# A gated attention and feed-forward kernel: the last batch cut into blocks of 512, 512, 512, 512, 512, 320 and 256 columns

## The chip, the cores and the metric

The kernel runs on one core of one Trainium2 chip. The metric is the device time of one execution in microseconds (us). A run gives that time; a profiled execution also gives its span, from the first to the last instruction, and a trace of every instruction.

## The reference, cut to what matters

```
u, v: [4, 3136, 256]    z: [4, 3136, 64]    w_in: [256, 1024]    conv_w: [3, 1024]    w_out: [1024, 256]
attn = relu(z @ z.T / 3136) ** 2            # per batch, 3136 x 3136
x    = u * (attn @ v)                       # [4, 3136, 256]
h    = relu(x @ w_in)                       # [4, 3136, 1024]
conv = sum over k of conv_w[k] * h shifted by k - 1 along the sequence, zeros outside
y    = (h * sigmoid(conv)) @ w_out          # [4, 3136, 256]
```

## The kernel before

Each batch is cut along its sequence into seven blocks of 448 query columns, 28 blocks in all. All values are float32, and every product of matrices is made of three matmuls on a high and a low part (`hi*lo`, `hi*hi`, `lo*hi`). ScalarE (ACT) makes the high part by a rounding copy, and VectorE (DVE) makes the low part by a subtraction.

For block `n` the keys are taken in 13 steps `p` of a pair of 128-key tiles (the last step is a single tile). TensorE works in an order written out by hand: `attend(n, p, False)`, then the pieces of the feed-forward that are due (`middle`), then `scores` of the step three further on, then `attend(n, p, True)`, then the rest of a due down-projection (`end`). In `scores`, `attend`, `up_half` and `down_half` each matmul uses 64 rows of the array and is issued beside one on the other 64 rows. In what follows such a pair of half matmuls, or one matmul on all 128 rows, is called a **slot**. A block costs 147 slots of `attend`, 37.5 of `scores`, 48 of the up-projection and 48 of the down-projection, 280.5 together; their number doesn't depend on the width of the block.

Per step ACT runs `relu_scores` (two tiles from PSUM bank pair `ps_s`) and `round_attn`; DVE runs `multiply` (which squares the relu) and `split_attn`. `ps_s` holds one pair of tiles, so `scores` waits for the `multiply` of the pair before.

The feed-forward of block `m` (four pairs `F` of 128 channels) runs during the attention of block `m + 1` and the first steps of `m + 2`, at the steps that the tables `UP_FIRST` to `COPY_Y_AT` give: `up_half`, `relu_h`, `first_tap` on ACT, `convolve` and `convolve_last` on DVE, `gate` (ACT), `apply_gate` (DVE), `round_gated` (ACT), `split_gated` (DVE), `down_half`. Each engine's queue is strictly in the order of its own program. All pairs share `g_sb` (two buffers), and one `g_hi` and `g_lo`, so `round_gated` waits for the down-projection of the pair before.

After the 13 steps of block 27 there is no attention left. The down-projections of pairs 2 and 3 of block 26 are still to come, and the whole feed-forward of block 27 runs alone, in the order of `START_ALONE` and `STAGE_ALONE`: `up` for each of eight tiles, `down` for each pair, on all 128 rows. It starts with `gate_by_u` (`x_sb`, line 627), `round_x`, `split_x`. At the end `copy_y` copies `ps_y` and one DMA stores it.

Of the kernel before, what the change touches and what calls it, by code (L numbers as in the profile page):

```python
# [15 lines left out]
BLOCK = 448  # L16
HALO = TAPS // 2
HWIDE = HALO * 2 + BLOCK + HALO * 2
GWIDE = BLOCK + 2 * HALO
GPITCH = 512  # L20
PER_BATCH = SEQ // BLOCK
BLOCKS = BATCHES * PER_BATCH
# [17 lines left out]
assert SEQ % BLOCK == 0 and SEQ - (TILES - 1) * P == QK == HALF and TILES % 2 == 1 and VTILES == 2 and TAPS == 3  # L40
# [43 lines left out]
UP_FIRST = {1: 0, 4: 1, 7: 2, 10: 3}  # L84
UP_SECOND = {2: 0, 5: 1, 8: 2, 11: 3}
TAP0_AT = {3: 0, 6: 1, 9: 2, 12: 3}
TAP1_AT = {3: 0, 6: 1, 9: 2, 14: 3}
TAP2_AT = {5: 0, 8: 1, 9: 2, 15: 3}
GATE_AT = {6: 0, 9: 1, 10: 2, 16: 3}
ROUND_G_AT = {7: 0, 10: 1, 14: 2, 17: 3}  # L90
DOWN_AT = {9: 0, 12: 1, 16: 2, 19: 3}
COPY_Y_AT = 20
LONGEST = 21
WINDOW_AT = 3

START_ALONE = (2, 6, 10, 14)
STAGE_ALONE = {"relu": 2, "tap0": 2, "tap1": 3, "tap2": 4, "gate": 4, "gated": 7, "round": 7, "split": 9, "down": 11}
STEPS_ALONE = START_ALONE[FP - 1] + STAGE_ALONE["down"] + 1


def up_alone(f):
    return START_ALONE[f // 2] + f % 2


def tile_alone(f, stage):
    return up_alone(f) + STAGE_ALONE[stage]


def pair_alone(F, stage):
    return START_ALONE[F] + STAGE_ALONE[stage]  # L110


def program(nc, z_win, z_all, v_all, u_win, w_all, conv_w, out):
    with ExitStack() as ctx:
# [12 lines left out]
        z_mv = sb("z_mv", [P, 2, 2, BLOCK], F32R)  # L127
        z_raw = sb("z_raw", [P, BLOCK])
# [7 lines left out]
        attn = sb("attn", [P, 3, 2, BLOCK])  # L136
        attn_hi = shifted("attn_hi", 6, BLOCK)
        attn_lo = shifted("attn_lo", 6, BLOCK)

        u_sb = sb("u_sb", [P, CM, BLOCK])  # L140
        x_sb = sb("x_sb", [P, CM, BLOCK])
        x_hi = shifted("x_hi", CM, BLOCK)
        x_lo = shifted("x_lo", CM, BLOCK)
        h_sb = sb("h_sb", [P, FT, HWIDE])
        g_sb = sb("g_sb", [P, 2, 2, GWIDE])
        g_hi = shifted("g_hi", 2, GPITCH)
        g_lo = shifted("g_lo", 2, GPITCH)
        y_sb = sb("y_sb", [P, CM, GWIDE])
# [42 lines left out]
        y_ready = sem("y_ready")  # L191

# [6 lines left out]
        def outputs(m):  # L199
            return GWIDE if closes(m) else BLOCK  # L200

# [23 lines left out]
        def due(n, p, table):  # L225

            return [(m, table[s]) for m, s in in_flight(n, p) if m < BLOCKS - 1 and s in table]

# [13 lines left out]
        def _(sp):  # L242
# [11 lines left out]
            def load_block(n):  # L254
# [8 lines left out]
                sp.dma_start(u_sb[:, :, :], u_win[n]).then_inc(u_loaded, 16)  # L263

                if n + 1 < BLOCKS:
                    sp.wait_ge(z_split, n + 1)
                    sp.dma_start(z_raw[:, :], z_win[n + 1]).then_inc(z_loaded, 16)
# [16 lines left out]
            sp.dma_start(z_raw[:, :], z_win[0]).then_inc(z_loaded, 16)  # L284
# [8 lines left out]
            store(BLOCKS - 1)  # L293
            sp.wait_ge(y_stored, BLOCKS * 16)
# [3 lines left out]
        def _(pe):  # L298
            mm = nc.tensor.matmul

            def scores(n, p):
# [9 lines left out]
                for k, (w, z) in enumerate(((z_hi, 1), (z_lo, 0), (z_hi, 0))):  # L311
                    for e in members(p):
                        rows = (UPPER, LOWER)[e]
                        done = mm(ps_s[:, e, 0:BLOCK], w[rows, at:at + P], z_mv[rows, n % 2, z, :],  # L314
                                  start=k == 0, stop=k == 2)
                        if k == 2:
                            done.then_inc(scores_ready, 1)

            def attend(n, p, second):
# [9 lines left out]
                for e in members(p):  # L329
                    j = 2 * p + e  # L330
                    for k, (v, a) in enumerate(((v_hi, attn_lo), (v_hi, attn_hi), (v_lo, attn_hi))):
                        for rows, c in ((UPPER, turn), (LOWER, 1 - turn)):
                            done = mm(ps_av[:, c, 0:BLOCK], v[rows, j * MODEL + c * P:j * MODEL + (c + 1) * P],  # L333
                                      a[rows, 2 * slot(n, p) + e, :],
# [4 lines left out]
            def up_half(m, F, second):  # L339
# [11 lines left out]
                for c in range(CM):  # L351
                    for w, x in ((w_hi, x_hi), (w_hi, x_lo), (w_lo, x_hi)):
                        for rows, e in ((UPPER, turn), (LOWER, 1 - turn)):
                            at = c * FF + (2 * F + e) * P
                            done = mm(ps_h[:, e, 0:BLOCK], w[rows, at:at + P], x[rows, c, :],  # L355
# [5 lines left out]
            def down_half(m, F, second):  # L361
# [11 lines left out]
                turn = int(second)  # L373
                for e in range(2):
# [419 lines left out]
```

## Time and profile before

| | |
|---|---|
| median of 3 runs | 1629.54 us (1628.88 to 1630.14) |
| the profiled execution's own time | 1625.84 us |
| its span | 1624.1 us, granted clock 0.999 |
| TensorE matmul busy | 1596.8 us (98%) |
| TensorE weight load busy | 1555.1 us (96%) |
| VectorE busy | 1378.5 us (85%) |
| ScalarE busy | 1171.2 us (72%) |
| first instruction of `x_sb` of the last block | at 1578.43 us of the span |

Busy is the time in which an engine had at least one instruction under way. PE is TensorE's matmuls, PEld its weight loads. Matmuls are pipelined, so the duration of one is longer than the time from its start to the start of the next.

### The profile page before, as it was taken

What the parts mean: (1) busy time and instruction counts of PE and PEld (TensorE: products, weight loads), DVE (VectorE), ACT (ScalarE), POOL (GpSimd) and SP (SyncE); (2) the same over time, 40 slices, a digit from 0 to 9 for tenths busy, and PEclk for the clock granted to TensorE, in tenths of its full rate; (3) what the DMA queues carried; (4) which work ended last, traced back from release to release, by engine and by line L of the source; (5) the groups of instructions that cost most, each with busy time, mean ns of one, the idle gap of its engine ahead of it and who ended that gap; (6) DMA issues with size and microseconds to landing.
All of it is one profiled execution on the core that took longest, in us unless ns stands there. A gap on an engine that the chain in (4) does not pass through costs nothing.

```text
span 1624.1 us, 37637 instructions
## 1 busy us (share of the span) xinstructions
PE 1596.8 (98%) x15588; PEld 1555.1 (96%) x15588; DVE 1378.5 (85%) x1903; ACT 1171.2 (72%) x2010; POOL 35.8 (2%) x28
## 2 busy tenths in 40 slices
PE   7999999999999999999999999999999999999996
PEld 6999999999999999999999999999999999999995
DVE  6798888899988888889988888888998888888875
ACT  6776777777777677678776767767887776767765
POOL 5300000000000000000000000000000000000000
PEclk9999999999999999999999999999999999999999
DMA  4100000112000000011200000002110000000000
GB/s 140 56 18 13 18 30 30 51 39 69 16 19 29 30 13 19 30 51 53 59 29 13 19 30 13 30 18 68 53 42 30 13 30 18 30 13 18 24 13 23
DMA packets 26425, 53.16 MB, mean 33 GB/s; under 512 B 2704, under 2 KB 13456, under 8 KB 26256
## 3 DMA queue, kind: packets, MB, share of 16 engines
q1 hardware_dynamic: 26256, 50.76, 9.7%
q8 instruction: 124, 2.03, 0.5%
q14 instruction: 45, 0.37, 0.1%
HBM read 37.89 MB, written 12.85 MB: 31 GB/s over the span
## 4 chain that ended last, share of the span: by engine, by line
PE 93%; DVE 4%; ACT 2%; issue 1%; POOL 0%; DMA 0%; ACTq 0%; SPq 0%; DVEq 0%
PE ps_av L333 49%; PE ps_h L355 16%; PE ps_y L378 15%; PE ps_s L314 13%; DVE g_sb L650 1%; DVE attn_lo L619 1%; DVE attn L612 1%; DVE g_sb L642 0%; DVE g_lo L662 0%; DVE g_sb L656 0%; ACT attn_hi L486 0%; PE ps_y L408 0%; DVE x_sb L627 0%; ACT attn L477 0%; DVE v_lo L691 0%
## 5 line engine op out<-in xcount | busy, mean ns | idle before, releaser
L477 ACT ACTIVATE attn<-ps_s 128x448 f32<-128x448 f32 x700 | 344.6, 543 | 420.8 <-PE ps_s L314 420.7
L333 PE MATMUL ps_av<-attn_lo,v_hi 64*128 64x448 f32 x2744 | 625.5, 362 | 2.3 <-DVE x_sb L627 2.0
L333 PE MATMUL ps_av<-attn_hi,v_hi 64*128 64x448 f32 x2744 | 622.8, 361 | 0.0
L333 PE MATMUL ps_av<-attn_hi,v_lo 64*128 64x448 f32 x2744 | 621.5, 360 | 0.0
L612 DVE SCALAR_TENSOR_TENSOR attn<-ps_s,attn 128x448 f32<-128x448 f32 x700 | 405.0, 618 | 162.3 <-ACT attn L477 158.8
L619 DVE TENSOR_TENSOR attn_lo<-attn,attn_hi 128x896 fp32r<-128x896 f32 (+1 forms) x364 | 385.8, 1060 | 56.9 <-ACT attn_hi L486 31.3
L333 PEld LDWEIGHTS ps_av<-attn_lo,v_hi 64*128 64x128 f32 x2744 | 353.8, 184 | 14.5 <-issue 4.1
L333 PEld LDWEIGHTS ps_av<-attn_hi,v_lo 64*128 64x128 f32 x2744 | 354.9, 184 | 4.8
L333 PEld LDWEIGHTS ps_av<-attn_hi,v_hi 64*128 64x128 f32 x2744 | 355.0, 184 | 4.5
L486 ACT ACTIVATE attn_hi<-attn 128x896 fp32r<-128x896 f32 (+1 forms) x364 | 336.8, 925 | 0.0
L314 PE MATMUL ps_s<-z_mv,z_hi 64*128 64x448 f32 x1400 | 314.5, 364 | 9.6 <-DVE z_lo L691 5.8
L378 PE MATMUL ps_y<-g_hi,w_hi 64*128 64x448 f32 (+1 forms) x848 | 205.2, 362 | 0.1
L378 PE MATMUL ps_y<-g_hi,w_lo 64*128 64x448 f32 (+1 forms) x848 | 203.4, 361 | 0.0
L378 PE MATMUL ps_y<-g_lo,w_hi 64*128 64x448 f32 (+1 forms) x848 | 203.3, 360 | 0.0
L355 PE MATMUL ps_h<-x_hi,w_lo 64*128 64x448 f32 x864 | 195.5, 359 | 0.0
L355 PE MATMUL ps_h<-x_lo,w_hi 64*128 64x448 f32 x864 | 195.5, 359 | 0.0
L355 PE MATMUL ps_h<-x_hi,w_hi 64*128 64x448 f32 x864 | 194.8, 358 | 0.0
L314 PEld LDWEIGHTS ps_s<-z_mv,z_hi 64*128 64x128 f32 x1400 | 171.7, 185 | 15.1 <-DVE attn L612 5.8
L314 PE MATMUL ps_s<-z_mv,z_lo 64*128 64x448 f32 x700 | 173.6, 365 | 0.0
L642 DVE SCALAR_TENSOR_TENSOR g_sb<-h_sb,taps,g_sb 128x448 f32<-128x448 f32 (+1 forms) x224 | 144.3, 684 | 3.0 <-ACT g_sb L520 3.0
L650 DVE SCALAR_TENSOR_TENSOR g_sb<-h_sb,taps,g_sb 128x448 f32<-128x448 f32 (+1 forms) x224 | 142.8, 678 | 0.0
L520 ACT ACTIVATE g_sb<-h_sb,taps 128x448 f32<-128x448 f32 (+1 forms) x224 | 137.5, 664 | 0.2
(49 smaller groups left out, 1694.6 us busy)
## 6 DMA issues: line engine op xcount, KB each, us to landing
u_sb<-u_win SPq DMA_DIRECT2D x28, 448.0 KB, 3.3
raw<-v_all SPq DMA_DIRECT2D x48, 256.0 KB, 2.9
out<-y_sb SPq DMA_DIRECT2D x24, 448.0 KB, 3.3
z_raw<-z_win SPq DMA_DIRECT2D x28, 224.0 KB, 3.5
raw<-z_all SPq DMA_DIRECT2D x12, 256.0 KB, 3.8
raw<-w_all SPq DMA_DIRECT2D x8, 256.0 KB, 2.7
out<-y_sb SPq DMA_DIRECT2D x4, 450.0 KB, 2.6
raw<-v_all SPq DMA_DIRECT2D x4, 128.0 KB, 2.1
```

The lines of the kernel that those rows point to most:

```text
L314: done = mm(ps_s[:, e, 0:BLOCK], w[rows, at:at + P], z_mv[rows, n % 2, z, :], start=k == 0, stop=k == 2)
L333: done = mm(ps_av[:, c, 0:BLOCK], v[rows, j * MODEL + c * P:j * MODEL + (c + 1) * P], a[rows, 2 * slot(n, p) + e, :], start=p == 0 and not ...
L355: done = mm(ps_h[:, e, 0:BLOCK], w[rows, at:at + P], x[rows, c, :], start=k == 0 and not second, stop=k == 3 * CM - 1 and second)
L378: done = mm(ps_y[:, c, 0:outputs(m)], w[rows, at:at + P], g[rows, e, 0:outputs(m)], start=F == 0 and e == 0 and k == 0 and not second, sto ...
L477: act.activation(attn[:, slot(n, p), e, :], ps_s[:, e, 0:BLOCK], ACT.Relu, scale=1.0 / SEQ / SEQ).then_inc(relu_ready, 1)
L486: act.activation(attn_hi[:, at:at + k, :], attn[:, slot(n, p), 0:k, :], ACT.Copy).then_inc(attn_rounded, 1)
L520: act.activation(g_sb[:, f // 2 % 2, f % 2, 0:outputs(m)], h_sb[:, f, 0:outputs(m)], ACT.Copy, scale=taps[:, 0, f:f + 1]).then_inc(tap0_re ...
L612: dve.scalar_tensor_tensor(a, ps_s[:, e, 0:BLOCK], 0.0, a, ALU.max, ALU.mult).then_inc(attn_ready, 1)
L619: dve.tensor_tensor(attn_lo[:, at:at + k, :], attn[:, slot(n, p), 0:k, :], attn_hi[:, at:at + k, :].bitcast(F32), ALU.subtract).then_inc(a ...
L642: dve.scalar_tensor_tensor(g, h_sb[:, f, HALO:HALO + outputs(m)], taps[:, 1, f:f + 1], g, ALU.mult, ALU.add).then_inc(tap1_ready, 1)
L650: dve.scalar_tensor_tensor(g, h_sb[:, f, 2 * HALO:2 * HALO + outputs(m)], taps[:, 2, f:f + 1], g, ALU.mult, ALU.add).then_inc(conv_ready, 1)
```

## The change

- The blocks of batches 0 to 2 stay at 448. Those of batch 3 (blocks 21 to 27) are 512 columns five times, then 320, then 256. Their sum is 3136 as before. Every instruction that ran over `BLOCK` columns now runs over `WIDTHS[n]`.
- The feed-forward of block 26 follows a table of its own (`NARROW`): its down-projections are at steps 8, 10, 12 and 13, where before they were at 9, 12, 16 and 19. Its parts `g_hi` and `g_lo` lie in parts of `v_hi` and `v_lo` that the last block's attention has done with, one place for each pair, so `round_gated` waits for `attn_used` in place of `down_done`.
- The feed-forward of block 27 alone runs in 8 steps (`ALONE`) in place of 26. `up` writes to banks `ps_h`, `ps_s`, `ps_av`, `ps_h`; `down` writes to `ps_s`. Pairs 0 to 2 are gated in the buffers of `attn`, pair 3 in `g_sb`; high and low parts lie in `v_hi` and `v_lo`, one place for each pair. `carry_h` of block 27 has a second small copy, which writes the zeros behind the shorter block.
- During block 27 ACT does `relu_h` ahead of `relu_scores` (`relu_pairs`), where elsewhere it is behind.
- The last `down` does column half 0 of the output first (c outside e). ACT copies half 0, DVE copies half 1, and each is stored by a DMA of its own.

```diff
-BLOCK = 448
+EVEN, TAPER = (448,) * 7, (512,) * 5 + (320, 256)
+WIDTHS = EVEN * 3 + TAPER
...
+NARROW = {
+    "up first": {1: 0, 3: 1, 5: 2, 7: 3},
+    "up second": {2: 0, 4: 1, 6: 2, 8: 3},
+    "tap0": {3: 0, 5: 1, 7: 2, 9: 3},
+    "tap1": {3: 0, 5: 1, 7: 2, 9: 3},
+    "tap2": {4: 0, 6: 1, 8: 2, 10: 3},
+    "gate": {5: 0, 7: 1, 9: 2, 11: 3},
+    "round": {6: 0, 8: 1, 10: 2, 12: 3},
+    "down": {8: 0, 10: 1, 12: 2, 13: 3},
+    "copy y": {14: 0},
+}
+ALONE = {
+    "up": {0: 0, 1: 1, 2: 2, 3: 3},
+    "taps": {0: 0, 1: 1, 2: 2, 3: 3},
+    "gate": {1: 0, 2: 1, 3: 2, 4: 3},
+    "round": {2: 0, 3: 1, 4: 2, 5: 3},
+    "down": {4: 0, 5: 1, 6: 2, 7: 3},
+}
+STEPS_ALONE = 8
...
+        def gated(m, F):
+            if m == BLOCKS - 1 and F < FP - 1:
+                return attn[:, F]
+            return g_sb[:, (F if m < BLOCKS - 1 else 0) % 2]
+
+        def gated_parts(m, F):
+            if m < BLOCKS - 2:
+                return g_hi, g_lo
+            step = 2 * PITCH if m == BLOCKS - 2 else 2 * LAST_PITCH
+            at = (FP * 2 * PITCH if m == BLOCKS - 1 else 0) + F * step
+            return [part[:, at:at + step].rearrange("p (r k) -> p r k", r=2)[:, :, SHIFT:] for part in (v_hi, v_lo)]
+
+        def down_bank(m):
+            return ps_s if m == BLOCKS - 1 else ps_y
+
+        def up_bank(F):
+            return (ps_h, ps_s, ps_av, ps_h)[F]
...
             for t in range(STEPS_ALONE):
-                for m, F in due(BLOCKS, t, DOWN_AT):
+                for F in alone(t, "up"):
+                    up(BLOCKS - 1, F)
+                for m, F in due(BLOCKS, t, "down"):
                     down(m, F)
-                for f in range(FT):
-                    if up_alone(f) == t:
-                        up(BLOCKS - 1, f)
-                for F in range(FP):
-                    if pair_alone(F, "down") == t:
-                        down(BLOCKS - 1, F)
+                for F in alone(t, "down"):
+                    down(BLOCKS - 1, F)
...
                 act.activation(h[:, :, 0:2 * HALO], before, ACT.Copy).then_inc(carried, 1)
+                if m == BLOCKS - 1:
+                    end = 2 * HALO + WIDTHS[m]
+                    act.activation(h[:, :, end:end + 2 * HALO], zeros[:, :, :], ACT.Copy).then_inc(carried, 1)
...
                 act.wait_ge(gated_ready, m * FP + F + 1)
-                if m + F > 0:
+                if m >= BLOCKS - 2:
+                    act.wait_ge(attn_used, 2 * ((BLOCKS - 1) * PAIRS + pairs_under(m, F)))
+                elif m + F > 0:
                     act.wait_ge(down_done, 2 * (m * FP + F))
...
             for t in range(STEPS_ALONE):
+                for F in alone(t, "taps"):
+                    relu_h(m, 2 * F, True)
+                    relu_h(m, 2 * F + 1, True)
+                    first_tap(m, 2 * F)
+                    first_tap(m, 2 * F + 1)
+                feed(BLOCKS, t)
+                for F in alone(t, "gate"):
+                    gate(m, F)
+                for F in alone(t, "round"):
+                    round_gated(m, F)
+            act.wait_ge(down_done, 2 * m * FP + 2 * FP - 1)
+            act.wait_ge(y_stored, m * 16)
+            act.activation(y_sb[:, 0, 0:outputs(m)], down_bank(m)[:, 0, 0:outputs(m)], ACT.Copy).then_inc(y_closed[0], 1)
...
+            dve.wait_ge(down_done, 2 * m * FP + 2 * FP)
+            dve.wait_ge(y_stored, m * 16)
+            dve.tensor_copy(y_sb[:, 1, 0:outputs(m)], down_bank(m)[:, 1, 0:outputs(m)]).then_inc(y_closed[1], 1)
```

## Rows read from the trace of the kernel before

**Rows 1.** The page: busy time by engine; the chain that ended last, by engine.

```profile
PE 1596.8 (98%) x15588; PEld 1555.1 (96%) x15588; DVE 1378.5 (85%) x1903; ACT 1171.2 (72%) x2010; POOL 35.8 (2%) x28
...
PE 93%; DVE 4%; ACT 2%; issue 1%; POOL 0%; DMA 0%; ACTq 0%; SPq 0%; DVEq 0%
```

**Rows 2.** Waits, 100 to 1500 us: total us, times, longest.

```profile
ACT attn L477 <- PE ps_s L314: 376.0, 297, 2.1
DVE attn L612 <- ACT attn L477: 131.5, 223, 1.1
...
PE ps_av L333 <- DVE x_sb L627: 0.5, 3, 0.2
```

**Rows 3.** Windows: one block of the loop; from the last x_sb to the end.

```profile
core 0: us, PE busy (x) PEld busy (x) DVE busy (x) ACT busy (x) POOL busy (x), PEclk, DMA share, GB/s
...
1578.43:1624.10 45.67, 30.26 (x142) 24.71 (x138) 26.61 (x34) 23.64 (x36) 0.00 (x0) 0.95 0.05 21
1467.36:1524.04 56.68, 56.68 (x565) 54.70 (x562) 48.01 (x67) 40.34 (x70) 0.00 (x0) 1.00 0.07 22
```

**Rows 4.** The chain, in order of time: start us, us, what.

```profile
1545.85 2.41 PE ps_av L333 x24
```

**Rows 5.** Timeline of TensorE: two matmuls near 9 us, two weight loads at 1590.

```profile
9.60 0.57 PE L314 MATMUL ps_s<-z_mv,z_lo 64*128 64x448 f32 x2
9.98 0.57 PE L314 MATMUL ps_s<-z_mv,z_hi 64*128 64x448 f32 x2
...
1590.31 0.19 PEld L408 LDWEIGHTS ps_y<-g_hi,w_hi 128*128 128x128 f32 x1 [3.10 <-DVE g_lo L662]
1590.42 0.19 PEld L408 LDWEIGHTS ps_y<-g_lo,w_hi 128*128 128x128 f32 x1
```

**Rows 6.** Groups by shape, VectorE: count, busy us, mean ns, idle before.

```profile
L612 DVE SCALAR_TENSOR_TENSOR attn<-ps_s,attn 128x448 f32<-128x448 f32 x700 | 405.0, 618 | 162.3 <-ACT attn L477 158.8
L642 DVE SCALAR_TENSOR_TENSOR g_sb<-h_sb,taps,g_sb 128x448 f32<-128x448 f32 x192 | 123.5, 684 | 0.0
L691 DVE TENSOR_TENSOR v_lo<-raw,v_hi 128x512 fp32r<-128x512 f32 x36 | 24.6, 683 | 0.0
L691 DVE TENSOR_TENSOR v_lo<-raw,v_hi 128x256 fp32r<-128x256 f32 x3 | 1.3, 417 | 0.0
```

**Rows 7.** Groups by shape, ScalarE.

```profile
L477 ACT ACTIVATE attn<-ps_s 128x448 f32<-128x448 f32 x700 | 344.6, 543 | 420.8 <-PE ps_s L314 420.7
L520 ACT ACTIVATE g_sb<-h_sb,taps 128x448 f32<-128x448 f32 x192 | 117.4, 664 | 0.0
L526 ACT ACTIVATE g_sb<-g_sb 128x896 f32<-128x896 f32 x96 | 91.2, 950 | 4.8 <-DVE g_sb L650 4.8
L468 ACT ACTIVATE v_hi<-raw 128x512 fp32r<-128x512 f32 x48 | 30.2, 629 | 0.0
L502 ACT ACTIVATE h_sb<-h_sb 128x4 f32<-128x4 f32 x96 | 19.6, 204 | 1.6 <-DVE g_sb L656 1.6
L468 ACT ACTIVATE v_hi<-raw 128x256 fp32r<-128x256 f32 x4 | 1.7, 423 | 0.0
```

**Rows 8.** Timeline after the last attention: start us, us, instruction, idle before.

```profile
1578.43 1.16 DVE L627 TENSOR_TENSOR x_sb<-ps_av,u_sb 128x448 f32<-128x448 f32 x2 [1.88 <-PE ps_av L333]
1580.48 1.21 ACT L520 ACTIVATE g_sb<-h_sb,taps 128x448 f32<-128x448 f32 x2
1581.75 0.19 PEld L393 LDWEIGHTS ps_h<-x_hi,w_hi 128*128 128x128 f32 x1 [1.06 <-DVE x_lo L632]
1610.88 0.47 PE L408 MATMUL ps_y<-g_hi,w_hi 128*128 128x450 f32 x1 [2.74 <-DVE g_lo L662]
1615.79 0.48 PE L408 MATMUL ps_y<-g_hi,w_hi 128*128 128x450 f32 x1 [2.23 <-DVE g_lo L662]
1617.22 0.58 PE L408 MATMUL ps_y<-g_hi,w_lo 128*128 128x450 f32 x1
1617.60 0.58 PE L408 MATMUL ps_y<-g_hi,w_hi 128*128 128x450 f32 x1
1621.03 0.35 SPq L282 DMA_DIRECT2D out<-y_sb  x1
```

**Rows 9.** DMA issues: KB each, median us from issue to landing.

```profile
out<-y_sb SPq DMA_DIRECT2D x4, 450.0 KB, 2.6
raw<-v_all SPq DMA_DIRECT2D x4, 128.0 KB, 2.1
```

More of the change, by code:

```diff
@@ L15 @@
 FF, TAPS = 1024, 3
-BLOCK = 448
+EVEN, TAPER = (448,) * 7, (512,) * 5 + (320, 256)
+WIDTHS = EVEN * 3 + TAPER
+WIDE = max(WIDTHS)
 HALO = TAPS // 2
[L18 to L22, printed above, removed]
+HWIDE = HALO * 2 + WIDE + HALO * 2
+PITCH = 512
+LAST_PITCH = 288
+PER_BATCH = len(EVEN)
+BLOCKS = len(WIDTHS)
+STARTS = [sum(WIDTHS[n - n % PER_BATCH:n]) for n in range(BLOCKS)]
 TILES = (SEQ + P - 1) // P
@@ L79, in piece_columns @@
     return len(z_pairs(k)) * P if kind == "z" else len(v_tiles(k)) * MODEL
[L84 to L92, printed above, removed]
+USUAL = {
[5 rows of a table added]
+    "gate": {6: 0, 9: 1, 10: 2, 16: 3},
+    "round": {7: 0, 10: 1, 14: 2, 17: 3},
+    "down": {9: 0, 12: 1, 16: 2, 19: 3},
+    "copy y": {20: 0},
+}
+NARROW = {
[5 rows of a table added]
+    "gate": {5: 0, 7: 1, 9: 2, 11: 3},
[9 more added lines that the diff above has]
+    "down": {4: 0, 5: 1, 6: 2, 7: 3},
+}
+STEPS_ALONE = 8
 LONGEST = 21
 WINDOW_AT = 3
[L96 to L110, printed above, removed]
 def program(nc, z_win, z_all, v_all, u_win, w_all, conv_w, out):
@@ L191, in program @@
         y_ready = sem("y_ready")
+        y_closed = [sem(f"y_closed{c}") for c in range(CM)]
         def batch_of(n):
@@ L292, in _ @@
             store(BLOCKS - 2)
-            store(BLOCKS - 1)
-            sp.wait_ge(y_stored, BLOCKS * 16)
+            m = BLOCKS - 1
+            for c in range(CM):
+                sp.wait_ge(y_closed[c], 1)
+                sp.dma_start(out[m, :, c, 0:outputs(m)], y_sb[:, c, 0:outputs(m)]).then_inc(y_stored, 16)
+            sp.wait_ge(y_stored, (BLOCKS + 1) * 16)
         @block.tensor
@@ L588, in _ @@
             for t in range(STEPS_ALONE):
-                for f in range(FT):
-                    if tile_alone(f, "relu") == t:
-                        relu_h(m, f, True)
-                if t < PAIRS:
-                    feed(BLOCKS, t)
-                for f in range(FT):
-                    if tile_alone(f, "tap0") == t:
-                        first_tap(m, f)
-                for F in range(FP):
-                    if pair_alone(F, "gate") == t:
-                        gate(m, F)
-                    if pair_alone(F, "round") == t:
-                        round_gated(m, F)
-            copy_y(m)
+                for F in alone(t, "taps"):
[11 more added lines that the diff above has]
+            act.activation(y_sb[:, 0, 0:outputs(m)], down_bank(m)[:, 0, 0:outputs(m)], ACT.Copy).then_inc(y_closed[0], 1)
         @block.vector
@@ L725, in _ @@
             for t in range(STEPS_ALONE):
-                if t < PAIRS:
-                    feed(BLOCKS, t)
-                for F in range(FP):
-                    if pair_alone(F, "tap1") == t:
-                        convolve(m, F)
-                    if pair_alone(F, "tap2") == t:
-                        convolve_last(m, F)
-                    if pair_alone(F, "gated") == t:
-                        apply_gate(m, F)
-                    if pair_alone(F, "split") == t:
-                        split_gated(m, F)
+                feed(BLOCKS, t)
+                for F in alone(t, "taps"):
+                    convolve(m, F)
+                    convolve_last(m, F)
+                for F in alone(t, "gate"):
+                    apply_gate(m, F)
+                for F in alone(t, "round"):
+                    split_gated(m, F)
+            dve.wait_ge(down_done, 2 * m * FP + 2 * FP)
+            dve.wait_ge(y_stored, m * 16)
+            dve.tensor_copy(y_sb[:, 1, 0:outputs(m)], down_bank(m)[:, 1, 0:outputs(m)]).then_inc(y_closed[1], 1)
         @block.gpsimd
@@ L761, in windows @@
     def windows(a):
-        rows = a.shape[1]
-        return a.reshape(BATCHES, rows, PER_BATCH, BLOCK).transpose(0, 2, 1, 3).reshape(BLOCKS, rows, BLOCK)
+        cut = np.zeros((BLOCKS, a.shape[1], WIDE), a.dtype)
+        for n, (first, width) in enumerate(zip(STARTS, WIDTHS)):
+            cut[n, :, :width] = a[n // PER_BATCH, :, first:first + width]
+        return cut
     zt = z.transpose(0, 2, 1)
```

200 lines of the change are left out of this document (112 added, 88 removed), and 5 rows, old and new, of the table USUAL.

## The prediction

> **What bounds the kernel now.** The page comes first: TensorE is busy for 98% of the span, and the chain that ended last is 93% TensorE [rows 1]. The waits say the same of the loop. In 1400 us TensorE waited 0.5 us for `x_sb` and for nothing else longer, while ACT waited 376 us for scores and DVE 131.5 us for ACT [rows 2]. So in the loop only TensorE's slots count, and each other engine has room. The windows show where that ends: one block of the loop takes 56.68 us with TensorE busy in all of it, but the 45.67 us from the last `x_sb` to the end have only 30.26 us of matmuls [rows 3]. There TensorE waits for DVE and ACT, which work on one channel pair at a time. A change of widths can gain only in this tail; in the loop it can only move work or add stalls.
>
> **A slot.** The chain has 24 half matmuls of `attend` in 2.41 us, 0.2008 us a slot [rows 4]. A whole block, 280.5 slots in 56.68 us [rows 3], gives 0.202 us. At the full granted clock (the 2.4 GHz level) 448 columns are 0.1867 us, so 0.015 us a slot come on top. At the lower level (1.2 GHz) two matmuls stand 0.38 us apart, where 448 columns are 0.373 us [rows 5]; the columns set the pace there. I take columns / 2.4 GHz + 0.0154 us: 0.2287 us at 512, 0.1487 at 320, 0.1221 at 256. No row has a width below 448, so this price is bounded from both sides: 0.105 us from below (two weight loads after a pause start 0.11 us apart, [rows 5]), and from above by the 0.202 of today, if something other than columns sets it. I take the value near the lower bound, because the load that follows another can start after 0.11 us. If all of the slot went with the columns (0.451 ns each), the sum below changes by 0.7 us.
>
> TensorE's weight load row is 96% full [rows 1]. The Trainium skill, page "Perfetto Trace Analysis", section "Identifying the Most-Contended Engine", judges TensorE's headroom by just this share, and by it narrow blocks have nothing to give. The page "TensorE: Matmul & The Clock Gate", section "LDWEIGHTS (loading the stationary operand)", gives columns / 1.2 for a load, about 107 ns for 128, which lies under a 256-column slot. The trace agrees with the second by its 0.11 us between loads. The sum by the second is the one below; by the first it is rival A's.
>
> **The loop.** The attention of batch 3 has 184.5 slots a block and the same 3136 columns: no change. Its feed-forward does change, since wider blocks 21 to 25 put more of it under the attention. Up-projections of blocks 0 to 26: 12096 columns before, 12288 after; 192 x 48 slots x 0.4167 ns = 3.8 us more. Down-projections before the last `x_sb`: blocks 0 to 25 have 11648 columns before and 11968 after, 320 x 48 slots; block 26 had pair 0 (12 slots of 448 = 5376 slot columns) and will have pairs 0 and 1 (24 slots of 320 = 7680). Together 17664 x 0.4167 ns = 7.4 us, and 12 more slots' fixed part 0.2 us. The last `x_sb` comes 11.4 us later by this.
>
> **Stalls in the narrow blocks.** DVE and ACT have a fixed part in each instruction, so they gain less from narrow tiles than TensorE. DVE takes 683 ns at 512 and 417 at 256 [rows 6]: 1.04 ns a column. From 618 ns at 448, `multiply` is 0.42 us at 256; from 684 a tap is 0.55 at 320. ACT takes 629 and 423 [rows 7]: 0.80 ns a column, a relu of 0.39 us at 256. Back to back an instruction costs about 0.08 us less on DVE (two of 0.615 in 1.16 us) and 0.1 less on ACT [rows 8]. In block 27 DVE has 19 `multiply` (0.34 each, 6.5), 11 `split_attn` (ten of 0.60 and one of 0.34: 6.3), x (1.3), the feed-forward of 26 (16 x 0.47 + 8 x 0.74 = 13.4) and the rest of 25 at 512 (4 x 0.67 + 3 x 1.14 = 6.1): 33.6 us. TensorE has 175.5 slots of 0.1221 (scores of the first three steps are done in block 26), 84 of 0.1487 for block 26 and 24 of 0.2287 for block 25: 39.4 us. DVE is at 85%, ACT by the same working at 28 us or 71%. In one block of today DVE is 85% busy by whole durations [rows 3], about 75% back to back, so cover shrinks but is there. By steps it is uneven: in step 1 DVE has 3.8 us for TensorE's 2.7 (15 slots of 0.1221, 6 of 0.1487), in step 3 it has 3.4 for 5.4. `scores` waits for the `multiply` of the pair before, the nearest wait; between two `scores` TensorE has at least 2.3 us of other slots while up-projections are due (12 of 0.1221 and 6 of 0.1487), and two relus, the second `multiply` and hand-overs take some 1.4, plus 0.65 of `relu_h`, which now stands ahead of `relu_scores` in the ACT queue. That holds with 0.3 us to spare. I take 1 us of stalls for both narrow blocks; from below 0 (more cover than counted), from above 6 us (0.5 us at each of the last dozen `scores`). In block 26 the sums are 2.9 to 4.0 us of DVE a step against 3.6 to 4.9, with one step of 5.4 against 4.9; in the 512 blocks the ratio is better than today's. The new wait of `round_gated` on `attn_used` costs nothing: pair F is rounded at step 6 + 2F and needs the attention only up to step 2F + 1, and for block 27 all of it, which is over; should it hold, `gate` and `relu_scores` would queue behind it on ACT. DMAs are small and early: `u_sb` and `z_raw` loads hide under whole blocks.
>
> **The tail**, from the last `x_sb` (0). `gate_by_u` 0.76, `round_x` 0.63, `split_x` 0.68 us and hand-overs of 0.05: the first `up` at 2.2 (before: 1578.43 to 1581.75, 3.3 us [rows 8]). Under it TensorE finishes `down` of block 26 pair 2. The first tile is there at 3.2. From then on ACT sets the pace, its queue holding per pair two small copies (0.2 each [rows 7]), two relus, two taps (0.51), then gate and round of 516 columns (950 - 0.8 x 380 = 0.65 us each): 2.05 us for the first six and 1.2 for the last two. In order: taps of pair 0 end at 5.3, of pair 1 at 8.5, `copy_y` of 26 at 9.1, gate 0 at 9.7, taps of pair 2 at 11.65, gate 1 12.2, round 0 12.8, taps 3 14.7, gate 2 15.25, round 1 15.8. DVE (0.40 a tap, 0.61 for 516 columns) ends the last tap of pair 3 at 16.0; gate 3 at 16.7, round 2 17.35, `apply_gate` 3 at 17.9, round 3 at 18.55, `split_gated` 3 at 19.3. `up` of all pairs is done by 9.9. `down` 0 goes at 14.2, `down` 1 only when its split is done at 17.25, so `down` 1 to 3 are 36 slots in a row: 4.5 us at the full clock, 21.8. But TensorE idled from 9.9 to 14.2. Before, after idle stretches of 2.74 and 2.23 us, matmuls stood 0.38 us apart instead of 0.2, at half clock [rows 8]. I expect the same here and a slot of 0.215 for some of these 36: with 13 of them 1.2 us more, none or all 36 (3.3 us) the bounds. So 23.2, then DVE's copy of half 1 0.45, then the DMA: 1621.03 to the end 3.0 us for 450 KB, 0.5 less for 129 KB [rows 8, 9], 2.55. Tail 26.2 us, before 45.67; 19.5 less.
>
> **Sum.** 1578.43 + 11.4 + 1 + 26.2 = 1617.0 us of span against 1624.1, 7 us less. The execution's own time lay 1.7 us above its span (1618.8), and the median of runs 3.7 above that: 1622.5.
>
> **Rivals.**
> A. Weight loads set the narrow slots (slower). For it: a load lasts 0.19 us and the next matmul follows just after it; the row is 96% full. Against it: after a pause the second load starts 0.11 us after the first, with the first still listed for 0.19 [rows 5]. At 0.184 a slot, the slots of 320 (184.5 + 48 + 24) and of 256 columns (184.5 and the last 36) cost 9.1 + 11.4 + 2.2 = 22.7 us: 1645. The gain is gone at 0.151 a slot, and at 0.158 the kernel is slower by 0.2%. Chance 0.12.
> B. DVE or ACT bounds the narrow blocks. For it: 85% and uneven steps; against it: sums below TensorE's. Stalls of 6 us and a low clock for all of the last 36 slots (2 us more): 1629.5, no change. Chance 0.14.
> C. A narrow slot costs a little more than I say, 0.14 at 256 and 0.16 at 320: the same 477 slots, 6.8 us, 1629.3. Chance 0.06.
> D. A wide slot carries none of the 0.0154: five blocks of 512, 1402 slots, 21.6 us less, 1601. Against it, the slots of 448 and a pause-free stretch of them carry it everywhere [rows 3, 4]. Chance 0.03. The Trainium skill, "TensorE: Matmul & The Clock Gate", section "Back-to-back issue gap", has columns / 2.4 + 2.5 ns; the trace has 15 ns at 448 and does not agree. By that rule the gain would be 18 us, an estimate.
> Mine 0.65, its own range 1619 to 1626.
>
> **The numbers.** 0.2% of this kernel's time, 3.3 us, is about what a measurement can tell from no change. Faster takes mine but for 0.03, D, and 0.04 of B (small stalls): 0.69. Same takes those 0.03, 0.08 of B and C: 0.17. Slower is A and 0.02 of B: 0.14. The range runs to B and C's side, 1618.5 to 1630.5, leaving out A and D.
>
> **What would show it.** The last `x_sb` near 1590.8; 24 half matmuls of `attend` in 1.47 us at 256 columns and 2.74 at 512; block 27 near 40 us with waits of TensorE for L612's successor under 1 us; after the last `x_sb` 26 us, in them a stretch at half clock. The prediction is wrong if the narrow slots don't shrink with their columns, or if TensorE waits for `multiply` in block 27 at most steps.

## The result and the profile after

The changed kernel took 1626.62 us (median of 20 runs, 1625.19 to 1627.28); the kernel before took 1628.93 us beside it (20 runs, 1625.90 to 1631.19). The ratio is 0.9985, with a 95% interval of 0.9978 to 0.9992: 2.3 us or 0.15% faster. I had 1622.5 us and most of the chance on more than 0.2% faster. The direction holds; two thirds of the gain is missing. The time lies in the stated range of 1618.5 to 1630.5 us, but outside the 1619 to 1626 of my own account, on the side of rivals B and C. The profiled execution took 1623.4 us of span, against 1624.1 before.

The page of the changed kernel, busy time by engine and the chain by engine, which answers to [rows 1]:

```profile
PE 1601.8 (99%) x15600; PEld 1550.9 (96%) x15600; DVE 1378.3 (85%) x1904; ACT 1169.5 (72%) x2014; POOL 35.8 (2%) x28
...
PE 94%; DVE 4%; ACT 1%; issue 0%; DMA 0%; POOL 0%; ACTq 0%; SPq 0%
```

The windows of the changed kernel: blocks 21 to 25, block 26, block 27 (each from one first `x_sb` to the next), and from the last `x_sb` to the end. The last row answers to the 45.67 us of [rows 3].

```profile
core 0: us, PE busy (x) PEld busy (x) DVE busy (x) ACT busy (x) POOL busy (x), PEclk, DMA share, GB/s
1185.33:1505.64 320.31, 320.02 (x2789) 305.69 (x2788) 268.36 (x338) 223.85 (x352) 0.00 (x0) 1.00 0.07 22
1505.64:1555.86 50.22, 50.22 (x570) 48.53 (x568) 43.24 (x67) 36.51 (x70) 0.00 (x0) 1.00 0.06 21
1555.86:1598.46 42.60, 40.90 (x580) 38.87 (x578) 35.77 (x67) 30.49 (x68) 0.00 (x0) 1.00 0.06 20
1598.46:1623.40 24.94, 16.54 (x120) 15.24 (x118) 14.21 (x30) 13.72 (x36) 0.00 (x0) 0.93 0.07 25
```

And the same seven blocks in the kernel before:

```profile
1184.32:1578.43 394.11, 393.94 (x3902) 383.36 (x3900) 335.61 (x464) 282.53 (x484) 0.00 (x0) 1.00 0.07 22
```

The tail shrank by 20.7 us, a little more than the 19.5 foretold. But the last `x_sb` came at 1598.46 us, not at 1590.8. The seven blocks took 413.1 us against 394.1, 19.0 more where I had 12.4. TensorE is busy in all of that but 2.0 us, 1.7 of them in block 27, so most of the extra is slots, not waits. Pieces of the chain of the changed kernel in a block of 512, in the block of 320 and in the block of 256 (start, us, what; 24 half matmuls are 12 slots):

```profile
1336.53 2.80 PE ps_av L375 x24
1341.43 2.76 PE ps_av L375 x24
...
1517.46 1.76 PE ps_av L375 x24
...
1559.26 1.42 PE ps_av L375 x24
```

They give 0.230 to 0.233 us a slot at 512, where I had 0.2287, 0.147 at 320, where I had 0.1487, and 0.118 at 256, where I had 0.1221. A whole block of 512 took 65.33 us (first `x_sb` at 1311.33 and 1376.66), 0.2329 us for each of 280.5 slots.

### The profile page after: what moved, and what is told of

It reads as the page before. It is cut to its first block, busy times and chain, and to the rows that moved or that the text cites. A ratio compares the mean times of both kernels' runs of the same rounds, so it can differ in the third digit from the quotient of the medians.

```text
span 1623.4 us, 37668 instructions
## 1 busy us (share of the span) xinstructions
PE 1601.8 (99%) x15600; PEld 1550.9 (96%) x15600; DVE 1378.3 (85%) x1904; ACT 1169.5 (72%) x2014; POOL 35.8 (2%) x28
## 4 chain that ended last, share of the span: by engine, by line
PE 94%; DVE 4%; ACT 1%; issue 0%; DMA 0%; POOL 0%; ACTq 0%; SPq 0%
PE ps_av L375 49%; PE ps_h L397 16%; PE ps_y L421 15%; PE ps_s L356 13%; DVE attn_lo L681 1%; DVE attn L673 1%; PE ps_s L457 0%; ACT attn_hi L533 0%; DVE g_sb L720 0%; DVE g_sb L714 0%; DVE x_sb L690 0%; DVE g_sb L706 0%; ACT attn L524 0%; DVE v_lo L757 0%; PE ps_h L441 0%
## 5 line engine op out<-in xcount | busy, mean ns | idle before, releaser
L524 ACT ACTIVATE attn<-ps_s 128x448 f32<-128x448 f32 (+3 forms) x700 | 344.4, 543 | 431.7 <-PE ps_s L356 431.6
L375 PE MATMUL ps_av<-attn_lo,v_hi 64*128 64x448 f32 (+3 forms) x2744 | 633.2, 363 | 2.4 <-DVE x_sb L690 2.1
L375 PE MATMUL ps_av<-attn_hi,v_hi 64*128 64x448 f32 (+3 forms) x2744 | 628.4, 361 | 0.0
L375 PE MATMUL ps_av<-attn_hi,v_lo 64*128 64x448 f32 (+3 forms) x2744 | 628.0, 361 | 0.0
L673 DVE SCALAR_TENSOR_TENSOR attn<-ps_s,attn 128x448 f32<-128x448 f32 (+3 forms) x700 | 405.0, 618 | 170.0 <-ACT attn L524 167.0
L681 DVE TENSOR_TENSOR attn_lo<-attn,attn_hi 128x896 fp32r<-128x896 f32 (+4 forms) x364 | 385.9, 1060 | 56.9 <-ACT attn_hi L533 31.4
L533 ACT ACTIVATE attn_hi<-attn 128x896 fp32r<-128x896 f32 (+4 forms) x364 | 336.8, 925 | 0.0
L356 PE MATMUL ps_s<-z_mv,z_hi 64*128 64x448 f32 (+3 forms) x1400 | 318.0, 366 | 9.2 <-DVE z_lo L757 5.4
L421 PE MATMUL ps_y<-g_hi,w_hi 64*128 64x448 f32 (+2 forms) x832 | 206.5, 368 | 0.0
L706 DVE SCALAR_TENSOR_TENSOR g_sb<-h_sb,taps,g_sb 128x448 f32<-128x448 f32 (+4 forms) x218 | 141.2, 689 | 0.0
L714 DVE SCALAR_TENSOR_TENSOR g_sb<-h_sb,taps,g_sb 128x448 f32<-128x448 f32 (+4 forms) x218 | 140.1, 684 | 0.0
```

The costliest lines, as they stand in the source:

```text
L356: done = mm(ps_s[:, e, 0:WIDTHS[n]], w[rows, at:at + P], z_mv[rows, n % 2, z, 0:WIDTHS[n]], start=k == 0, stop=k == 2)
L375: done = mm(ps_av[:, c, 0:WIDTHS[n]], v[rows, j * MODEL + c * P:j * MODEL + (c + 1) * P], a[rows, 2 * slot(n, p) + e, 0:WIDTHS[n]], start= ...
L421: done = mm(ps_y[:, c, 0:outputs(m)], w[rows, at:at + P], g[rows, e, 0:outputs(m)], start=F == 0 and e == 0 and k == 0 and not second, sto ...
L524: act.activation(attn[:, slot(n, p), e, 0:WIDTHS[n]], ps_s[:, e, 0:WIDTHS[n]], ACT.Relu, scale=1.0 / SEQ / SEQ).then_inc(relu_ready, 1)
L533: act.activation(attn_hi[:, at:at + k, 0:WIDTHS[n]], attn[:, slot(n, p), 0:k, 0:WIDTHS[n]], ACT.Copy).then_inc(attn_rounded, 1)
L673: dve.scalar_tensor_tensor(a, ps_s[:, e, 0:WIDTHS[n]], 0.0, a, ALU.max, ALU.mult).then_inc(attn_ready, 1)
```

## The experiments

Each ran beside the kernel before on the same chip; the ratio is to that.

### The copy of y earlier

Block 27 has one clear stall. Timeline of the changed kernel, TensorE and then ACT:

```profile
1585.34 0.31 PE L397 MATMUL ps_h<-x_hi,w_lo 64*128 64x320 f32 x2
1587.18 0.42 PE L421 MATMUL ps_y<-v_hi,w_hi 64*128 64x320 f32 x2 [1.53 <-ACT y_sb L595]
...
1583.42 0.66 ACT L524 ACTIVATE attn<-ps_s 128x256 f32<-128x256 f32 x2 [1.60 <-PE ps_s L356]
1583.97 0.63 ACT L533 ACTIVATE attn_hi<-attn 128x512 fp32r<-128x512 f32 x1
1584.49 0.74 ACT L580 ACTIVATE g_sb<-g_sb 128x640 f32<-128x640 f32 x1
1585.12 1.01 ACT L574 ACTIVATE g_sb<-h_sb,taps 128x320 f32<-128x320 f32 x2
1586.02 1.02 ACT L595 ACTIVATE y_sb<-ps_y 128x1024 f32<-128x1024 f32 x1
```

The new table puts the first down-projection of block 26 at step 8 (before: 9), and it needs bank `ps_y`, which `copy_y` of block 25 frees. That copy is the last thing in ACT's step 7. The edit:

```diff
             def step(n, p):
                 if n == BLOCKS - 1:
+                    if p == 7:
+                        copy_y(BLOCKS - 3)
                     relu_pairs(n, p)
...
                 for m, F in due(n, p, "copy y"):
-                    copy_y(m)
+                    if n < BLOCKS - 1 or m != BLOCKS - 3:
+                        copy_y(m)
```

> The changed kernel, with the copy of y of block 25 done at the head of ScalarE's step 7 of block 27 in place of its end. In the changed kernel TensorE stood still for 1.7 us there, because the first down-projection of block 26 needs the bank that this copy frees. Theory one (the stall is real time): it goes, the last x_sb comes 1.5 us earlier than 1598.5 us and the span is 1621.9. Theory two (VectorE and ScalarE set the end of block 27 anyway, as the chain between 1588 and 1598 us says): the x_sb stays within 0.5 us and the span within 0.5 us of 1623.4.

Measured: 1624.93 us (11 runs), ratio 0.998 (0.9971 to 0.9989). Windows, block 27 and the tail:

```profile
1555.46:1596.30 40.84, 40.69 (x580) 38.89 (x578) 35.79 (x67) 30.45 (x68) 0.00 (x0) 1.00 0.06 21
1596.30:1622.80 26.50, 17.87 (x120) 16.48 (x118) 14.21 (x30) 13.72 (x36) 0.00 (x0) 0.87 0.07 23
```

Theory one holds for the loop: block 27 lost 1.76 us and TensorE is busy in all but 0.15. But theory two has a part too. In the changed kernel the last `x_sb` does not start when the attention is done:

```profile
1596.98 0.28 PE L375 MATMUL ps_av<-attn_hi,v_lo 64*128 64x256 f32 x2
...
1597.72 0.83 DVE L720 TENSOR_TENSOR g_sb<-h_sb,g_sb 128x640 f32<-128x640 f32 x1 [0.81 <-ACT g_sb L580]
1598.46 0.75 DVE L690 TENSOR_TENSOR x_sb<-ps_av,u_sb 128x256 f32<-128x256 f32 x2
```

The last matmul of `attend` ends at 1597.26, and `x_sb` starts 1.2 us later, because an `apply_gate` of block 26, itself late by a wait of 0.81 us for ACT, stands before it in DVE's queue. With the early copy it is 1.1 us; in the kernel before, and with widths alone below, it is 0.14. A busy TensorE hides this: it works on the down-projection of block 26 meanwhile. So VectorE and ScalarE do set the last microsecond of block 27. In this execution the tail was 1.6 us longer, with a mean granted clock of 0.87 in place of 0.93 (matmuls of 258 columns 0.21 us apart until 1615.5 us, in the changed kernel until 1614.6), so the span moved by 0.6 only. The intervals of the two ratios overlap, so the timed runs alone don't show how much of the 1.76 us is kept.

### Widths alone, order alone

Widths alone is the kernel before with `WIDTHS[n]` for `BLOCK`, and with the small copy of zeros behind the last block:

```diff
-BLOCK = 448
+EVEN, TAPER = (448,) * 7, (512,) * 5 + (320, 256)
...
+                if m == BLOCKS - 1:
+                    end = 2 * HALO + WIDTHS[m]
+                    act.activation(h[:, :, end:end + 2 * HALO], zeros[:, :, :], ACT.Copy).then_inc(carried, 1)
```

> The widths alone (five blocks of 512, 320, 256), with the tables, the banks, the order after the last attention and the single store of the kernel before. Theory one (the widths cost in the loop, because a slot of 512 columns takes 0.232 us and not 0.2287, and give back in the tail): last x_sb at 1595 us (12 slots of 0.148 fewer ahead of it and no stall on the bank of y), tail some 31 us (two thirds of 45.67, as most of its instructions have a fixed part), span 1626, slower than before by 2 us. Theory two (the widths are what gained, the order nothing): span 1623 to 1624.

Order alone is the changed kernel with 448 everywhere:

```diff
-EVEN, TAPER = (448,) * 7, (512,) * 5 + (320, 256)
+EVEN, TAPER = (448,) * 7, (448,) * 7
...
-WIDE = max(WIDTHS)
+WIDE = 450
...
-            step = 2 * PITCH if m == BLOCKS - 2 else 2 * LAST_PITCH
-            at = (FP * 2 * PITCH if m == BLOCKS - 1 else 0) + F * step
+            step = 2 * PITCH
+            at = F * step
...
                 if m >= BLOCKS - 2:
                     act.wait_ge(attn_used, 2 * ((BLOCKS - 1) * PAIRS + pairs_under(m, F)))
+                    if m == BLOCKS - 1:
+                        act.wait_ge(down_done, 2 * ((BLOCKS - 2) * FP + F + 1))
```

> The new tables, banks, order and two stores with all 28 blocks at 448 columns. The parts of the gated tiles of block 27 lie where those of block 26 lay, and round_gated of block 27 waits for the down-projection of 26 there. Theory one (the order gives most, and the widths pay more in the loop than they bring in the tail): last x_sb at 1580.8 us (before, plus 12 slots of 0.2), tail 35 us (24.9 and, per pair, 1.2 us more of ScalarE, 1.2 in the x chain, 3 in the matmuls at the end, 0.7 in copy and store), span 1616, 7 us below the changed kernel. Theory two (narrow blocks are what makes the tail short): tail over 41 us and span over 1622.

Measured: widths alone 1629.87 us (11 runs), ratio 1.0017 (1.0008 to 1.0026). Order alone 1621.49 us (5 runs), ratio 0.9965 (0.9953 to 0.9978). Windows of the seven blocks and the tail, widths alone:

```profile
1186.57:1595.19 408.62, 408.29 (x3902) 390.83 (x3900) 344.18 (x465) 288.79 (x484) 0.00 (x0) 1.00 0.07 22
1595.19:1628.90 33.71, 20.38 (x142) 17.99 (x138) 18.07 (x34) 16.95 (x40) 0.00 (x0) 0.87 0.05 18
```

order alone:

```profile
1186.05:1584.13 398.08, 396.64 (x3924) 389.48 (x3922) 340.02 (x471) 285.18 (x488) 0.00 (x0) 1.00 0.07 22
1584.13:1621.30 37.17, 28.04 (x132) 23.57 (x128) 21.85 (x30) 19.81 (x36) 0.00 (x0) 0.90 0.07 25
```

| | seven blocks, us | tail, us | both | ratio |
|---|---|---|---|---|
| before | 394.1 | 45.7 | 439.8 | 1 |
| widths alone | 408.6 | 33.7 | 442.3 | 1.0017 |
| order alone | 398.1 | 37.2 | 435.3 | 0.9965 |
| both (the change) | 413.1 | 24.9 | 438.1 | 0.9985 |

This is the answer to the case. The widths shorten the tail by 12.0 us (12.2 under the new order) and lengthen the loop by 14.5 (15.0). They cost 0.17% by themselves. The order gains 0.35%, and the change is the sum of the two within the intervals. Each tail is that of one execution, and the granted clock in it differs (0.95 before, then 0.87, 0.90 and 0.93 down the table), so a single tail is known to a microsecond or two; the ratios don't rest on it. My expectation of order alone had the sign and the place right, but not the size: 398.1 us in the blocks where I had some 396.5 (the same stall on `ps_y` stands there), and a tail of 37.2 for 35. Widths alone had a tail of 33.7 for 31.

The 15.0 us can be counted. Feed-forward that moves under the attention: (192 x 48 + 320 x 48 - 128 x 24) slot columns x 0.4167 ns = 9.0 us. Five blocks of 512: 1402 slots of 0.2329 where 0.2018 us plus 64 columns are 0.2285: 6.2 us. Together 15.2; the slots of 256 columns, cheaper than so reckoned, take some 0.7 us off.

### The price of a slot at other widths

```diff
-EVEN, TAPER = (448,) * 7, (512,) * 5 + (320, 256)
+EVEN, TAPER = (448,) * 7, (508, 496, 480, 464, 448, 416, 324)
...
-            step = 2 * PITCH if m == BLOCKS - 2 else 2 * LAST_PITCH
+            step = 2 * PITCH
```

The parts of the gated tiles are shared as in order alone, with its added wait of `round_gated`.

> Batch 3 in blocks of 508, 496, 480, 464, 448, 416 and 324 columns, otherwise as the changed kernel with shared places for the gated parts. It is there for the price of a slot at each width. Theory one (the dearer slot of 512 belongs to 512 itself, a full bank): 508 and 496 cost columns / 2.4 plus 0.0145, 0.226 and 0.221 us. Theory two (the surplus grows with the width: 0.012 at 256, 0.0145 at 448, 0.018 at 512): 0.2295 at 508, 0.2235 at 496, 0.2155 at 480.

One run, 1625.83 us. Pieces of the chain, 12 slots each, of the blocks of 508, 496, 480, 464, 448, 416 and 324 columns:

```profile
1198.52 2.75 PE ps_av L375 x24
...
1275.98 2.70 PE ps_av L375 x24
...
1318.99 2.62 PE ps_av L375 x24
...
1381.07 2.52 PE ps_av L375 x24
...
1441.07 2.41 PE ps_av L375 x24
...
1498.38 2.27 PE ps_av L375 x24
...
1551.74 1.76 PE ps_av L375 x24
```

That is 0.229, 0.225, 0.218, 0.210, 0.201, 0.189 and 0.147 us a slot. Columns at 2.4 GHz taken off, 17, 18, 18, 17, 14, 16 and 12 ns are left. Theory one falls: 508 and 496 carry 17 and 18 ns, not 14.5, so a full bank is not the reason. Theory two is near from 464 up (0.2295, 0.2235 and 0.2155 foretold at 508, 496 and 480, and 0.229, 0.225 and 0.218 found) but the surplus doesn't simply grow: 448 has less than 416 and less than 464. By column 448 is the cheapest of all widths here, 0.448 ns against 0.451 to 0.455 at the other six of this run. Why isn't known from these runs, and the figures of all widths but 448 and 512 are from one execution or, at 320 and 256, from blocks of the other runs.

### relu_h behind relu_scores

```diff
             def feed(n, p):
...
-                if n < BLOCKS - 1:
-                    relu_pairs(n, p)
+                relu_pairs(n, p)
...
             def step(n, p):
-                if n == BLOCKS - 1:
-                    relu_pairs(n, p)
```

> The changed kernel with relu_h behind relu_scores in block 27 too, as in all other blocks. Theory one (order of the two on ScalarE moves little, as TensorE has slack on both sides): last x_sb within 0.7 us of 1598.5 us. Theory two (relu_h behind holds up the next up-projection and with it TensorE, as the slots are short there): block 27 longer by 2 us or more than 42.6 us.

Measured: 1630.11 us (10 runs), ratio 1.0004 (0.9994 to 1.0013). Block 27 took 45.9 us (from 1557.37) in place of 42.6: theory two. Waits in it:

```profile
PEld ps_h L397 <- ACT h_sb L562: 3.1, 3, 1.9
PE ps_h L397 <- ACT h_sb L562: 2.5, 2, 1.7
...
PE ps_y L421 <- ACT y_sb L595: 1.6, 1, 1.6
```

With `up_half` at every second step the next pair needs bank `ps_h` soon, and the new place of `relu_h` is worth 3.3 us. The two waits of TensorE are at steps 3 and 5. So a piece of the change that I had priced only as a delay of `relu_scores` is one that the narrow block needs.

### Better versions

Three kernels have the new order, the early copy and, as in order alone, the shared places with the added wait of `round_gated`, with other widths in batch 3:

```diff
+EVEN, TAPER = (448,) * 7, (448,) * 7
```

> The new order with all blocks at 448 and the copy of y of block 25 at the head of step 7 of block 27. With the copy at its end TensorE stood 1.36 us there. Theory one (the stall is real time, here too): block 27 is 57.3 us in place of 58.6 us, and the kernel is some 1.3 us below the 1621.5 us of the new order at 448, 0.4% below before. Theory two (ScalarE is late after it anyway): block 27 stays over 58 us.

```diff
+EVEN, TAPER = (448,) * 7, (448,) * 3 + (512,) * 3 + (256,)
...
+            step = 2 * (PITCH + SHIFT)
```

> Batch 3 in blocks of 448, 448, 448, 512, 512, 512 and 256, the new order, the early copy. By the prices that the runs so far give, against all blocks at 448: tail 12.2 us less; the feed-forward that moves under the attention 7.0 us more (up 192 x 48, down 128 x 48 and 64 x 24 slot columns of 0.4167 ns); three blocks of 512 with a slot 0.004 us dearer 3.5 us more, the 256 block 0.4 less. Theory one (only slot prices and moved work count): 2.1 us below all blocks at 448. Theory two (block 27 of 256 columns under the feed-forward of 512 makes VectorE the bound: 40 us back to back of 46): stalls of 3 us and more, not below it.

```diff
+EVEN, TAPER = (448,) * 7, (448,) * 4 + (512,) * 2 + (320,)
...
+            step = 2 * (PITCH + SHIFT)
```

> Batch 3 in blocks of 448 four times, 512, 512, 320, the new order, the early copy. Against all blocks at 448: tail 8.1 us less (two thirds of 12.2), moved feed-forward 4.5 more (up 128 x 48, down 64 x 48 and 64 x 24 slot columns), two dearer blocks of 512 2.3 more: 1.3 us below by theory one. Theory two as in the run before: no gain.

| batch 3 | us | ratio | seven blocks | tail |
|---|---|---|---|---|
| 448 x7 | 1620.92 | 0.9947 (0.9934 to 0.9959) | 396.7 | 36.3 |
| 448 x3, 512 x3, 256 | 1626.25 | 0.9982 (0.9973 to 0.9990) | 410.4 | 28.1 |
| 448 x4, 512 x2, 320 | 1622.67 | 0.9962 (0.9950 to 0.9975) | 405.4 | 30.3 |

Windows, from the first `x_sb` of block 20 to the last one and on to the end, in this order (both windows of each kernel):

```profile
1186.27:1582.94 396.67, 396.41 (x3924) 390.36 (x3922) 340.01 (x470) 285.19 (x488) 0.00 (x0) 1.00 0.07 22
1582.94:1619.20 36.26, 27.11 (x132) 22.92 (x128) 21.88 (x30) 19.81 (x36) 0.00 (x0) 0.95 0.07 26
```

```profile
1185.30:1595.66 410.36, 409.62 (x3944) 392.67 (x3940) 347.36 (x470) 290.73 (x488) 0.00 (x0) 1.00 0.06 22
1595.66:1623.80 28.14, 18.39 (x108) 16.60 (x108) 14.78 (x30) 14.37 (x36) 0.00 (x0) 0.88 0.08 29
```

```profile
1185.18:1590.55 405.37, 405.02 (x3938) 386.91 (x3936) 345.19 (x470) 288.78 (x488) 0.00 (x0) 1.00 0.07 22
1590.55:1620.80 30.25, 20.54 (x116) 18.12 (x114) 17.23 (x30) 16.28 (x36) 0.00 (x0) 0.94 0.07 29
```

All blocks at 448 with the new order is the best kernel: 8.8 us below before and, by the ratios, 0.38% below the changed kernel. Its block 27 took 57.16 us (57.3 foretold by theory one). The other two were foretold to be 2.1 and 1.3 us below it by theory one and are above it. The blocks cost 13.7 and 8.7 us more than with 448 (foretold 10.1 and 6.8), and the tail, which I had scaled from the change, gave 8.1 and 6.0 (foretold 12.2 and 8.1).

TensorE is busy in all but 0.7 and 0.4 us of the seven blocks, which looks as if VectorE held nothing up. The timeline of the kernel with 448 x3, 512 x3, 256 says otherwise (the last matmuls of `attend`; DVE; the first matmul of `up` for pair 0, of `down` for pair 3 of block 26, and of `up` for pair 1):

```profile
1591.69 0.28 PE L375 MATMUL ps_av<-attn_hi,v_lo 64*128 64x256 f32 x2
...
1594.52 1.23 DVE L725 TENSOR_TENSOR g_sb<-h_sb,g_sb 128x1024 f32<-128x1024 f32 x1 [1.12 <-ACT g_sb L580]
1595.66 0.75 DVE L695 TENSOR_TENSOR x_sb<-ps_av,u_sb 128x256 f32<-128x256 f32 x2
...
1597.86 0.39 PE L441 MATMUL ps_h<-x_hi,w_hi 128*128 128x256 f32 x1 [2.30 <-DVE x_lo L701]
...
1599.98 0.63 PE L457 MATMUL ps_y<-v_hi,w_hi 128*128 128x512 f32 x1
1603.71 0.28 PE L441 MATMUL ps_s<-x_hi,w_hi 128*128 128x256 f32 x1
```

A window of the same kernel just after the wait of 2.30 us:

```profile
1598.60:1602.10 3.50, 3.50 (x14) 3.05 (x14) 1.74 (x4) 1.87 (x6) 0.00 (x0) 0.51 0.00 0
```

The attention ends at 1591.97, and `x_sb` starts 3.7 us later, behind taps and an `apply_gate` of 512-column tiles. That is theory two: VectorE, and ScalarE before it, hold up the end of a narrow block that carries a wide feed-forward. In the kernel with 320 it is 2.2 us, with 448 throughout 0.1 us. TensorE fills the time with the down-projection of pair 2 and then has nothing: it waits 2.30 us for `x_lo`. The granted clock falls to half just after that (0.51 in the window), and the 12 slots of pair 3 of block 26 take 3.7 us, where in the changed kernel, 320 wide and at full clock, they take 1.8 (1602.17 to 1603.93). ACT gets the second pair of tiles 2.6 us later after `x_sb` than in the changed kernel, of the 3.2 us by which this tail is longer (28.1 to 24.9).

## Why the prediction was right in its direction and too large

- **What bounds the kernel.** Right. The gain is all in the tail, and the loop only pays. What I did not do was to set the two sides of the widths against each other: I summed widths and order together. The runs of each alone show that one of them loses. That the direction came out right is owed to the order; for the widths, which the change is mostly about, it was wrong.
- **A slot.** The step that failed first: "I take columns / 2.4 GHz + 0.0154 us: 0.2287 us at 512". It is 0.2329 over a whole block (12 slots 2.76 to 2.80 us). Blocks 21 to 25 took 320.3 us where these prices give 316.8: 3.5 us. Over all 1402 slots of 512 columns in batch 3, of which some 130 run during blocks 26 and 27, it is 0.0042 us a slot, 5.9 us. I had bounded the narrow widths with care and given the wide ones, which have most of the slots, no bound of their own except in rival D, on the side of a gain. The narrow price was a little high (0.118 for 0.1221 at 256): 0.7 us back.
- **The loop's moved work.** 11.4 us; the count of 9.0 us for the widths and 12 slots of 0.2 us for the order fits the measured blocks of all four kernels to about 1 us, with the dearer slots and the stall on `ps_y`. One count in it was off: of the down-projection of block 26 the traces have some 15 slots before the last `x_sb` in the kernel before and some 31 in the changed one (half matmuls by width in block 27), where I had 12 and 24. That is 0.4 us more.
- **Stalls.** The sums were near: DVE is busy for 35.8 us of block 27 by whole durations (I had 33.6 back to back), and the waits on `multiply` did not come. The stall that came was one that I did not name: `down_half` waits for `y_ready` at pair 0, and I costed the new table without that wait, 1.7 us. The early copy removes it. The late `x_sb` of block 27, 1.2 us after the attention, was not in my sum either: I counted DVE's work over the block, not what stands before `x_sb` at its end. Block 27 was 42.6 us for 39.4 and block 26 50.2 for 49.2, by the same prices.
- **The tail.** 24.94 us for 26.2. The order of the steps was as worked out. It came out 1.3 us shorter because of the clock, and that was luck. Timeline rows of the changed kernel:

```profile
1612.09 0.58 PE L457 MATMUL ps_s<-v_hi,w_hi 128*128 128x258 f32 x1 [3.76 <-DVE v_lo L727]
1612.47 0.42 PE L457 MATMUL ps_s<-v_lo,w_hi 128*128 128x258 f32 x1
1612.69 0.42 PE L457 MATMUL ps_s<-v_hi,w_lo 128*128 128x258 f32 x1
...
1619.51 0.28 PE L457 MATMUL ps_s<-v_hi,w_lo 128*128 128x258 f32 x1
1619.63 0.28 PE L457 MATMUL ps_s<-v_hi,w_hi 128*128 128x258 f32 x1
...
1619.83 0.39 ACT L663 ACTIVATE y_sb<-ps_s 128x258 f32<-128x258 f32 x1 [3.71 <-PE ps_s L457]
1620.24 1.09 SPq L335 DMA_DIRECT2D out<-y_sb  x2
1620.54 0.43 DVE L802 COPY y_sb<-ps_s 128x258 f32<-128x258 f32 x1 [3.69 <-PE ps_s L457]
```

  The copy of half 1 starts 22.1 us after the last `x_sb`; I had 23.2, with 13 of the last 36 slots at half clock. Half clock did come (matmuls 0.22 us apart at 1612.5, after 3.76 us of waiting), but it fell on `down` 0, which had time to spare: `down` 1 had to wait for its `split_gated` anyway. It was over when the last 36 ran, 0.12 us apart. In the profiled execution of the early copy it lasted longer (granted clock 0.87 over the tail), as the tail of 26.5 us shows.
- **The median.** I carried the profiled execution's 7 us over to the median of runs. The two profiled spans differ by 0.7 us, the medians by 2.3: one execution of either kernel is not worth more than a few us, as the runs of the kernel before alone reach from 1625.1 to 1631.7 us over the three comparisons. Their times go with the mean granted clock: a span of 1624.2 us at 0.999, of 1630.0 at 0.993. The profiled execution of the kernel before was one of the quick ones (1625.84 us), so it shows less of the gain than the medians do.
- **Rivals.** A (weight loads set the narrow slots) is refuted: 0.118 us a slot at 256 with a weight load row 91% full in block 27. B, in part: 1.7 us of stall on a bank, and 1.2 us in which DVE and ACT were late for the last `x_sb`; not the waits at `scores` that I had named. C is refuted (0.118 at 256 and 0.147 at 320, where it had 0.14 and 0.16), D is refuted with the sign turned: wide slots carry more, not less.

So by the spans 6.3 of the 7 us are missing. By the blocks they are: 3.5 in the dearer slots of 512 columns, 1.0 in block 26 (which still carries down- and up-projections of 512), 3.2 in block 27 of which 1.7 is the wait for `ps_y`, and 1.0 before block 21 (the `x_sb` of block 20 is at 1185.33 for 1184.32); less the 1 us allowed for stalls and 1.3 us that the tail gained. By cause, the 7.7 us of blocks 21 to 27 are 5.9 for the dearer slots of 512 columns, 1.7 for the bank and 0.4 for the miscounted down-projection, less 0.7 for the cheaper slots of 256: 7.3. The late `x_sb` is not a term beside them, as TensorE worked on that down-projection while it waited.

## What to carry to other kernels

When a change has two parts, price each by itself, with what it gains at the end and what it pays in the loop: a difference of 2% in the cost of a slot that is issued 1400 times was worth nearly as much as the whole gain that I expected. Moving work under a loop that is full to 100% is no saving by itself; it must remove more waiting than it adds work. And where a table brings a step forward, list every bank that the step writes and who empties it last. A busy engine can hide a wait: when the loop ends in a hand-over to another engine, look at when that engine starts, and not only at whether the first one idles.

## What the runs showed of the hardware

- The time from one matmul of a stream to the next, each with its own weights, is not columns plus a constant. With the columns at 2.4 GHz taken off it was 12 ns at 256, 13 at 320, 12 at 324, 16 at 416, 14 at 448, 17 at 464, 18 at 480 and 496, 17 at 508 and 17 to 20 at 512. The cheapest width by column was 448. At 1.2 GHz hardly any surplus was seen: 0.38 us apart at 448 columns, where the columns are 0.373 [rows 5], and 0.21 to 0.22 at 258, where they are 0.215 (timeline of the tail).
- Matmuls on 64 rows in pairs kept their pace down to 256 columns (0.118 us a slot), though each weight load is listed for 0.18 to 0.19 us: what is listed for a load is not what it occupies.
